# Loading all kv chunks into their own buffers and sharing the pooling between VectorE and TensorE

**Profiler page.** The page is one execution under the profiler, slowest core; times in us unless marked ns, Lnnn a source line. Parts: engine busy times, 40 slices in busy tenths (PEclk is TensorE's granted clock), DMA queues, the critical chain, the costliest instruction groups (busy, mean ns, idle before and its releaser), DMA issues.

```text
span 1673.7 us, 24800 instructions
## 1 busy us (share of the span) xinstructions
PE 1571.0 (94%) x5615; PEld 977.3 (58%) x5615; DVE 1310.5 (78%) x1980; ACT 1410.5 (84%) x2707; POOL 1245.4 (74%) x1352
## 2 busy tenths in 40 slices
PE   2899999999999999999999999999999999999975
PEld 2677767765565555555555555565555655556532
DVE  5667676652888888888888888888888888888886
ACT  2455555545999999999999999999999999999996
POOL 0011111102999999999999999999999999999998
PEclk9899999999999999999999999999999999999999
DMA  8100000000000000000000000000000000000000
GB/s 240 45 26 19 19 19 24 14 1 0 1 7 7 7 7 2 7 7 7 8 0 7 7 8 6 1 7 7 7 2 6 7 7 7 1 6 7 7 7 7
DMA packets 12283, 24.12 MB, mean 14 GB/s; under 512 B 1537, under 2 KB 1681, under 8 KB 11921
## 3 DMA queue, kind: packets, MB, share of 16 engines
q1 hardware_dynamic: 10896, 19.93, 3.8%
q10 hardware_dynamic: 1280, 3.22, 0.6%
HBM read 16.85 MB, written 6.29 MB: 14 GB/s over the span
## 4 chain that ended last, share of the span: by engine, by line
PE 47%; ACT 21%; issue 16%; DVE 8%; POOL 3%; ACTq 1%; DVEq 0%; POOLq 0%
PE banks L721 9%; PE banks L730 9%; PE banks L643 8%; PE banks L555 6%; PE banks L557 6%; PE banks L556 6%; ACT area L386 5%; ACT area L392 4%; DVE area L537 4%; ACT area L367 3%; ACT area L400 3%; PE banks L634 3%; ACT banks L374 2%; DVE banks L524 2%; ACT neg_part L407 1%
## 5 line engine op out<-in xcount | busy, mean ns | idle before, releaser
L252 POOL TENSOR_TENSOR area<-area 128x512 f32<-128x512 f32 x384 | 490.8, 1278 | 63.2 <-ACT area L400 63.1
L245 POOL TENSOR_TENSOR area<-area 128x512 f32<-128x512 f32 x384 | 496.4, 1293 | 42.4 <-issue 7.9
L555 PE MATMUL banks<-x_hi,win_lo 128*128 (+1 forms) x768 | 456.3, 594 | 2.3 <-DVE area L540 1.2
L730 PE MATMUL banks<-area,wout 128*128 128x512 f32 x768 | 401.9, 605 | 29.3 <-POOL area L245 27.3
L516 DVE SCALAR_TENSOR_TENSOR banks<-banks,ab_raw,area 128x512 f32<-128x512 f32 x384 | 291.2, 758 | 172.3 <-POOL area L252 170.5
L721 PE MATMUL banks<-neg_part,wout 128*128 128x512 f32 x768 | 391.9, 592 | 0.0
L524 DVE SCALAR_TENSOR_TENSOR banks<-area,abs_b,banks 128x512 f32<-128x512 f32 x384 | 287.7, 749 | 27.8 <-ACT area L386 26.0
L557 PE MATMUL banks<-x_hi,win_hi 128*128 (+1 forms) x768 | 303.3, 395 | 0.0
L556 PE MATMUL banks<-x_lo,win_hi 128*128 (+1 forms) x768 | 300.0, 391 | 0.0
L540 DVE SCALAR_TENSOR_TENSOR area<-banks,ab_raw,area 128x512 f32<-128x512 f32 x384 | 284.7, 741 | 0.0
L730 PEld LDWEIGHTS banks<-area,wout 128*128 128x128 f32 x768 | 140.8, 190 | 227.2 <-issue 118.1
(11 more groups left out here) (74 smaller groups left out, 1629.7 us busy)
## 6 DMA issues: line engine op xcount, KB each, us to landing
area<-in_kv_dram SPq DMA_DIRECT2D x24, 256.0 KB, 6.0
area<-in_q_dram SPq DMA_DIRECT2D x24, 256.0 KB, 2.6
out_dram<-area SPq DMA_DIRECT2D x24, 256.0 KB, 2.0
area<-in_moe_w_in_dram ACTq DMA_DIRECT2D x2, 1024.0 KB, 11.7
neg_part<-in_w_sr_dram ACTq DMA_DIRECT2D x1, 64.0 KB, 11.9
al_rows<-in_moe_alpha_dram ACTq DMA_DIRECT2D x1, 8.0 KB, 5.4
ab_raw<-in_moe_a_dram ACTq DMA_DIRECT2D x1, 2.0 KB, 7.7
ab_raw<-in_moe_b_dram ACTq DMA_DIRECT2D x1, 1.0 KB, 8.8
```

The source lines that it names most:

```text
L245: nc.gpsimd.tensor_tensor(rational[:, b, :], newton[:, b, :], ratio[:, b, :], ALU.mult).then_inc(s["rat_done"], 1)
L252: nc.gpsimd.tensor_tensor(cubic[:, b, :], sq[:, b, :], lin_p[:, b, :], ALU.mult).then_inc(s["cubic_done"], 1)
L555: nc.tensor.matmul(dst, w[1], x[0], start=start, stop=False)
L730: nc.tensor.matmul(banks[:, ACC2, :], wout2[:, c, :], rational[:, b, :], start=(c == 0), stop=(c == BLOCKS - 1)).then_inc(s["m2_done"], 1)
```

**Starting point.**

| | before |
|---|---|
| time, median of 3 | 1674.95 us |
| profiled execution | 1675.46 us, span 1673.7 us |
| PE, DVE, ACT, POOL busy | 94%, 78%, 84%, 74% |
| granted TensorE clock, mean | 0.992 |

**Reference program.**

```python
kv_pool = kv.reshape(B, H // 4, 4, W // 4, 4, C).mean(axis=(2, 4))   # 384x32 -> 768 keys
k = v = kv_pool.reshape(B, -1, C) @ w_sr
s = (q @ k.transpose(0, 2, 1)) / sqrt(C)
a = exp(s - s.max(-1)); a /= a.sum(-1) + 1e-9
x = a @ v                                                  # 12288 x 128
h = x @ w_in1                                              # 128 -> 2048
x = (max(h, 0) + alpha * min(h, 0)) @ w_out1
h = x @ w_in2
P = a0 + a1*h + a2*h**2 + a3*h**3
Q = 1 + |b0|*|h| + |b1|*h**2
out = (P / (Q + 1e-6)) @ w_out2
```

**Modification.** Before x_hi and x_lo are filled, their memory is used as an area "early" that holds all six kv chunks, w_in1, its transpose and the pooled sums; w_in2 is loaded later, into the memory of wout2. All kv loads are issued at once. VectorE sums 8 of the 16 pixels of a chunk; TensorE adds the other 8 and VectorE's sum by products with the identity, which accumulate in PSUM and come out transposed. Keys are made chunk by chunk and values in two halves. w_in2 is loaded after the values are copied and split after attention; wout1 is scaled at the end of attention, and wout2 is loaded after the split of w_in2.

```diff
+        with nc.sbuf_tensor("early", [P, 2 * tokens], F32) as early:
+            pass
...
-        kv_in = cut(2, PIXELS * P)
-        raw_in = [cut(ff), cut(ff)]
-        w_in1_t = cut(BLOCKS, P)
-
-        w_sr_sb = neg_part[:, 0, 2 * P:3 * P]
-        pooled = neg_part[:, 0, 0:2 * P].rearrange("p (b c) -> p b c", b=2)
+        kv_in = early[:, tokens:2 * tokens].rearrange("p (c n) -> p c n", c=CHUNKS)
+        raw_in = [early[:, tokens // 2:tokens // 2 + ff], wout2.rearrange("p b c -> p (b c)")]
+        w_in1_t = early[:, tokens // 2 + ff:tokens // 2 + 2 * ff].rearrange("p (b c) -> p b c", b=BLOCKS)
+
+        pooled = early[:, 0:keys].rearrange("p (c n) -> p c n", c=CHUNKS)
+        w_sr_sb = early[:, keys:keys + P]
+        q_in = neg_part
...
+        DVE_PIXELS, POOLED, VALUES = 2 * POOL_SIDE, (2, 3, 5, 6, 7, 2), (3, 6)
...
+            sp.dma_start(raw_in[0], w_in1).then_inc(s["ld_in1"], 16)
             for c in range(CHUNKS):
-                after(sp, s["pooled_done"], c - 1)
+                if c == 3:
+                    sp.dma_start(wout1[:], w_out1.rearrange("(b p) c -> p b c", p=P)).then_inc(s["ld_out1"], 16)
                 for r in range(POOL_SIDE):
-                    sp.dma_start(kv_in[:, c % 2, r * POOL_SIDE * P:(r + 1) * POOL_SIDE * P],
-                                 kv_rows[c * key_rows:(c + 1) * key_rows, :, r, :]).then_inc(s[f"ld_kv{c % 2}"], 16)
-            sp.wait_ge(s["lin_ready"], 1)
-            for g in (0, 1):
-                sp.dma_start(q_in[:, g, :], q_groups[g]).then_inc(s[f"ld_q{g}"], 16)
+                    sp.dma_start(kv_in[:, c, r * POOL_SIDE * P:(r + 1) * POOL_SIDE * P],
+                                 kv_rows[c * key_rows:(c + 1) * key_rows, :, r, :]).then_inc(s[f"ld_kv{c}{'aabb'[r]}"], 16)
             sp.wait_ge(s["v_done"], 2)
-            sp.dma_start(wout2[:], w_out2.rearrange("(b p) c -> p b c", p=P)).then_inc(s["ld_out2"], 16)
+            sp.dma_start(raw_in[1], w_in2).then_inc(s["ld_in2"], 16)
             with sp.Fori(0, GROUPS // 2 - 1) as pair:
                 for u in (0, 1):
                     sp.wait_ge(s["qt_ready"], pair * 2 + (1 + u))
                     sp.dma_start(q_in[:, u, :], q_groups[pair * 2 + (2 + u)]).then_inc(s[f"ld_q{u}"], 16)
 
+            sp.wait_ge(s["in2_lo_done"], 1)
+            sp.dma_start(wout2[:], w_out2.rearrange("(b p) c -> p b c", p=P)).then_inc(s["ld_out2"], 16)
             with sp.Fori(0, GROUPS) as g:
...
             attention_steps(act, attention)
+            weight_hi(raw_in[1], win2_hi, "in2")
...
-                dve.wait_ge(s[f"ld_kv{c % 2}"], 16 * POOL_SIDE * (c // 2 + 1))
-                after(dve, s["pooled_t_ready"], c - 1)
-                nc.vector.tensor_reduce(pooled[:, c % 2, :], kv_in[:, c % 2, :].rearrange("p (j c) -> p c j", j=PIXELS),
+                dve.wait_ge(s[f"ld_kv{c}a"], 32)
+                nc.vector.tensor_reduce(pooled[:, c, :],
+                                        kv_in[:, c, 0:DVE_PIXELS * P].rearrange("p (j c) -> p c j", j=DVE_PIXELS),
                                         AX.X, ALU.add).then_inc(s["pooled_done"], 1)
...
+                if isinstance(k, int) and k == GROUPS:
+                    dve.wait_ge(s["cols_done"], 1)
+                    nc.vector.tensor_tensor(wout1[:], wout1[:], one_minus_al[:].unsqueeze(2).broadcast_to([P, BLOCKS, P]),
+                                            ALU.mult).then_inc(s["out1_scaled"], 1)
...
             attention_steps(dve, attention)
+            weight_lo(raw_in[1], win2_hi, win2_lo, "in2")
...
             def pooled_transpose(c):
 
+                dst = banks[:, POOLED[c], 0:P]
+                if c == 4:
+                    pe.wait_ge(s["cols_done"], 1)
+                if c == CHUNKS - 1:
+                    pe.wait_ge(s["pooled_t_copied"], 1)
+                pe.wait_ge(s[f"ld_kv{c}b"], 32)
+                for j in range(DVE_PIXELS, PIXELS):
+                    nc.tensor.matmul(dst, kv_in[:, c, j * P:(j + 1) * P], ident[:], start=(j == DVE_PIXELS), stop=False)
                 pe.wait_ge(s["pooled_done"], c + 1)
-                after(pe, s["pooled_t_copied"], c - 1)
-                nc.tensor.transpose(banks[:, 4 + c % 2, 0:P], pooled[:, c % 2, :], ident[:]).then_inc(s["pooled_t_ready"], 1)
-
-            pooled_transpose(0)
-
-            pe.wait_ge(s["ld_in1"], 16)
...
+            def key_chunk(c):
+
+                if c == 0:
+                    pe.wait_ge(s["ld_wsr"], 16)
+                if c == 3:
+                    pe.wait_ge(s["lin_lo_done"], 1)
+                pe.wait_ge(s["pooled_t_copied"], c + 1)
+                nc.tensor.matmul(banks[:, c // 3, (c % 3) * P:(c % 3 + 1) * P], w_sr_sb, pooled_t[:, c * P:(c + 1) * P],
+                                 start=True, stop=True).then_inc(s["k_ready"], 1)
+                if c % 3 == 2:
+                    for j in range(3):
+                        last = nc.tensor.matmul(banks[:, VALUES[c // 3], (j + 1) * P:(j + 2) * P],
+                                                pooled_t[:, (c - 2 + j) * P:(c - 1 + j) * P], w_sr_sb, start=True, stop=True)
+                    last.then_inc(s["v_ready"], 1)
...
+            turn_in1()
+            pooled_transpose(0)
             queries(0, 0)
-            pe.wait_ge(s["k_lo_done"], 1)
+            pooled_transpose(1)
+            key_chunk(0)
+            pooled_transpose(2)
+            key_chunk(1)
+            linear_weight()
+            for c in range(3, CHUNKS):
+                pooled_transpose(c)
+                key_chunk(c - 1)
+            key_chunk(CHUNKS - 1)
+            pe.wait_ge(s["k_lo_done"], 2)
             pe.wait_ge(s["v_done"], 2)
-            for name in ("lin_lo_done", "in1_lo_done", "in2_lo_done"):
+            attention_steps(pe, attention)
+
+
+            for name in ("in1_lo_done", "lin_lo_done", "out1_scaled"):
                 pe.wait_ge(s[name], 1)
-            attention_steps(pe, attention)
...
-            pe.wait_ge(s["ld_out2"], 16)
...
+                        pe.wait_ge(s["in2_lo_done"], 1)
...
+                        pe.wait_ge(s["ld_out2"], 16)
```

More of the change, by code:

```diff
@@ L104, in build @@
         probs_t = cut(2, GROUP)
-        q_in = cut(2, GROUP)
         used[0] = 0
@@ L123, in build @@
         for name in (
-            "ld_kv0", "ld_kv1", "ld_wsr", "ld_in1", "ld_out1", "ld_in2", "ld_out2", "ld_al", "ld_ab", "ld_q0", "ld_q1", "st_out",
+            *(f"ld_kv{c}{part}" for c in range(CHUNKS) for part in "ab"), "ld_wsr", "ld_in1", "ld_out1", "ld_in2", "ld_out2", "ld_al", "ld_ab", "ld_q0", "ld_q1", "st_out",
             "ident0", "absb_col_done", "al_ready", "ident_ready", "pooled_done", "pooled_t_ready", "pooled_t_copied", "k_ready", "k_hi_done", "k_lo_done",
@@ L268, in _ @@
             nc.scalar.preload_act_table_set("natural_log_exp_and_others")
-            act.dma_start(raw_in[0], w_in1).then_inc(s["ld_in1"], 16)
+            act.dma_start(w_sr_sb, w_sr).then_inc(s["ld_wsr"], 16)
             act.dma_start(al_rows[:], alpha.rearrange("(b p) -> b p", p=P)).then_inc(s["ld_al"], 16)
@@ L272, in _ @@
             act.dma_start(ab_raw[:, 4:6], coef_q.partition_broadcast(P)).then_inc(s["ld_ab"], 16)
-            act.dma_start(wout1[:], w_out1.rearrange("(b p) c -> p b c", p=P)).then_inc(s["ld_out1"], 16)
-            act.dma_start(raw_in[1], w_in2).then_inc(s["ld_in2"], 16)
-            act.dma_start(w_sr_sb, w_sr).then_inc(s["ld_wsr"], 16)
+            for g in (0, 1):
+                act.dma_start(q_in[:, g, :], q_groups[g]).then_inc(s[f"ld_q{g}"], 16)
             def copy_pooled_t(c):
                 act.wait_ge(s["pooled_t_ready"], c + 1)
-                nc.scalar.activation(pooled_t[:, c * P:(c + 1) * P], banks[:, 4 + c % 2, 0:P], ACT.Copy,
+                nc.scalar.activation(pooled_t[:, c * P:(c + 1) * P], banks[:, POOLED[c], 0:P], ACT.Copy,
@@ L281, in copy_pooled_t, with keys_hi, copy_values @@
                                      scale=1.0 / PIXELS).then_inc(s["pooled_t_copied"], 1)
+            def keys_hi(h):
+                act.wait_ge(s["k_ready"], 3 * h + 3)
+                nc.scalar.activation(k_hi[:, h * HALF:(h + 1) * HALF], banks[:, h, 0:HALF], ACT.Copy).then_inc(s["k_hi_done"], 1)
+            def copy_values(h):
+                act.wait_ge(s["v_ready"], h + 1)
+                nc.scalar.activation(values[:, 3 * h:3 * h + 3, :].rearrange("p b c -> p (b c)"), banks[:, VALUES[h], P:4 * P],
+                                     ACT.Copy).then_inc(s["v_done"], 1)
@@ new lines, in in1_transposed, with weight_hi @@
+            def in1_transposed():
+                for n in range(4):
+                    act.wait_ge(s["in1_t_ready"], n + 1)
+                    nc.scalar.activation(w_in1_t[:, 4 * n:4 * n + 4, :].rearrange("p b c -> p (b c)"), banks[:, n % 2, :],
+                                         ACT.Copy).then_inc(s["in1_t_done"], 1)
+            def weight_hi(raw, hi, name):
+                act.wait_ge(s[f"ld_{name}"], 16)
```

(93 more changed lines are left out.)

**Forecast.** TensorE's work was taken to bound the load phase: attention some 9 us earlier, less 1.4 to 1.9 us at the seam, net about 7.5 us, giving 1667.3 us, range 1662.5 to 1671.5.

**Effect.** Run time went down by 0.66%.

The changed kernel takes 1664.61 us (median of 5; four of them lie between 1663.70 and 1664.64, and one, which took 2315.11 us at a mean granted TensorE clock of 0.655, is left out of the comparison). Against 1674.95 us before, the ratio is 0.9934, 95% interval 0.9922 to 0.9947: 10.3 us faster. The profiled execution took 1664.61 us, its span is 1662.8 us.

What follows compares the result with a forecast made beforehand.

Steps and rivals of the forecast that it cites:

- the buffer wait: Load phase: each kv chunk waits for one of two buffers; without this, about 9 MB stream without a stop.
- TensorE would end the phase: Load phase: TensorE, not DMA, ends it near 42 us, with about 34 us of work starting near 7 us.
- the price of one f32 128x128 product: TensorE in the load phase: 0.36 us per product of two passes, nine a chunk making 3.2 us, six chunks 19 us.
- The other mis-sized term: Loads of the load phase: about 9 MB at 260 to 300 GB/s, the last chunk landing near 33 us.
- the predicted start: End of the load phase: attention starts near 43 to 44 us, some 9 us earlier.
- pooling halves on VectorE: Load phase: VectorE's pooling of a kv chunk halves to about 1.8 us.
- moving w_in2 costs 1.4 to 1.9 us at the seam: Between last x_hi copy and first Relu: ScalarE's 1.9 us w_in2 conversion adds 1.4 to 1.9 us to the path.
- The half-clock rival: Load-phase pooling at half TensorE clock: 0.7 us a product, phase ends near 53 us, total 1676.5 us; no separate chance given.

**Why the time fell by 10 us, and where the prediction was right and wrong.**

The main cause: the load phase, which stands in front of everything else, ends about 10 us earlier (attention starts at 42.90 us in one trace and 41.35 in another, instead of 52.72), because the kv loads run without a pause and the engines behind them are at the same time fast enough to follow. Neither half does it alone. On one chip, where the full change gained 10.5 us (1675.61 to 1665.07), six buffers alone in the old kernel gained 2.5 us (1673.07), since VectorE, with all pooling and both weight splits, then worked 24.41 us without a pause up to 46 us. All of the change but the free-running loads gained 4.2 us there (1671.41) and 0.7 us on another chip (1672.79 against 1673.5): the stream had holes, and in the trace the last chunk came to TensorE at 42.40 instead of 36.95 us. The two parts add up to 6.7 us at most; the other 3.8 us or more exist only when both are there.

**That the buffer wait was the thing to remove, and the kernel would be faster: right.** The predicted 1667.3 us is 2.7 above the measured 1664.61, and the range of 1662.5 to 1671.5 held it.

**That TensorE would end the phase: wrong.** The prediction gave TensorE 34 us of work starting near 7 us and so an end near 42; the loads were to be done by 33 us. In a trace of the changed kernel TensorE was busy 25.69 of the 34.27 us up to the start of attention, and it waited for loads before four chunks. The loads ran until about 36 us, and the phase ended with the work behind the last chunk. With holes put back into the loads, and TensorE's work left as it is, the kernel took 6.3 us longer on the same chip. With all pooling taken off TensorE it did not get faster either but took 1667.55 us, though there VectorE had no room left. In the other trace the granted clock fell behind the wait for the fifth chunk, and TensorE came to the last chunk only at 38.61 us instead of 36.95: there its slower pace, not the amount of work, did delay the end by some 1.6 us.

**The term that was mis-sized** is the price of one f32 128x128 product, 0.36 us, taken from a group of 32 passes (two make a product) that took 5.7 us before. The same passes took 3.8 us after the change: 0.24 us per product. The mean of the old group mixed two paces. It started on an engine that had just stood idle for 6 us, and in the last of its microseconds there were 11 passes where the ones before had 7. The product ahead of the group, and stretches inside it, in the kernel before (a stretch's line has its window and length, then busy us of PE, PEld, DVE, ACT and POOL with counts, granted clock, DMA share, GB/s):

```profile
29.47 0.48 PE L568 MATMUL banks<-ident,neg_part 128*128 128x128 f32 x1 [5.98 <-DVE neg_part L419]
...
33.00:34.00 1.00, 1.00 (x7) 1.00 (x7) 1.00 (x1) 0.00 (x0) 0.00 (x0) 1.00 0.99 238
34.00:35.00 1.00, 1.00 (x11) 1.00 (x11) 1.00 (x1) 0.00 (x0) 0.00 (x0) 1.00 1.01 256
```

The pooling products show both paces: 16 passes took 2.02 us where TensorE had been working, and 3.75 after 3.50 us of idling in the run with the waits for two buffers put back. The other mis-sized term is the stream: 9 MB were to land by 33 us, and at some 265 GB/s the loads ended at about 36 us and the last chunk's products began at 36.95. One error made the work too long and the other the loads too short, with no work to follow them; that the predicted start (43 to 44 us) came out close to the measured 41.35 and 42.90 is luck.

**That pooling halves on VectorE: right** (1.91 us instead of 3.58), and the sharing is worth something for a reason that the prediction did not give. VectorE as the only pooler works 24.96 of 25.83 us and sets the end even when the loads are done by 33 us. Undoing the sharing cost 4 to 5 us by the ratios to the kernel before (0.9962, interval 0.9948 to 0.9976, against 0.9934 and 0.9939 for the changed kernel in two other sets of runs) and 2.5 to 2.9 by the times; the intervals touch or overlap a little, so the exact worth is not settled.

**That moving w_in2 costs 1.4 to 1.9 us at the seam of attention and layers: right in place, but not one size.** From the last x_hi copy to the first Relu it was 1.15 us before and is 2.30 after, so the move itself costs 1.15 us. What follows may add to it: in one of the two traces of the changed kernel the granted clock fell behind this wait, and from the first Relu to the tenth it took 17.08 us instead of 15.47, 1.6 us more. The stretch in that trace, and the same work in the other, where the granted clock is 1.00 instead of 0.90:

```profile
362.27:379.35 17.08, 16.44 (x47) 9.25 (x48) 2.29 (x1) 5.37 (x10) 0.00 (x0) 0.90 0.21 62
363.61:379.08 15.47, 14.83 (x47) 8.39 (x48) 2.29 (x1) 5.37 (x11) 0.00 (x0) 1.00 0.23 69
```

Of the six traces that have the conversion at the seam, three show the fall, after the same wait of some 2.3 us; none of the three with the wait of about 1.15 us does. Whether the move pays for itself is not clear of the noise: with w_in2 back in the load phase the wait was halved again, but 1.05 MB more stood in the stream, and the kernel took 1665.75 us, a ratio of 0.9948 to the kernel before on its chip, 1.5 to 2.3 us worse than the full change by the ratios and 0.7 to 1.1 by the times, with overlapping intervals. It had been put on another engine's queue than the kv loads and still held them up: TensorE got the first chunk at 15.00 us instead of 13.07 to 13.49, and the fifth at 35.77 instead of 34.01 to 34.67. The Trainium skill says the same (DMA: Bandwidth & Descriptors, section "Issuing engines are not separate DMA queues"): loads from different issuers run on the same DMA engines and interleave. The trace agrees, by these later chunks.

**What the prediction left out of its sum** is that making keys, values and queries during the loads shortens the tail. With them after the last chunk again the kernel took 1666.95 us, a ratio of 0.9954 to the kernel before on its chip and 2.5 to 3.4 us worse than the full change by the ratios (1.9 to 2.3 by the times), again with overlapping intervals; from the last pooling product to the first score product it was 5.00 us instead of 2.54.

**The half-clock rival: partly seen.** The prediction's slow case had TensorE at half clock through all of the pooling, at 0.7 us a product, and the phase ending near 53 us. Its sum does not give that: 54 products at 0.7 instead of 0.36 us make 34 us of work into some 52, which from 7 us on ends near 59. Of the changed kernel two executions were traced. In both the first chunk's 16 passes ran at about half pace, 3.79 and 3.39 us. Later the granted clock fell to 0.51 in one of them, for one chunk, after TensorE had idled 2.2 us for a load; its 16 passes took 3.43 us, and attention started at 42.90. In the other trace the clock stayed at 1.00 after a wait of 2.1 us, the passes took 2.02, and attention started at 41.35. The Trainium skill (TensorE: Matmul & The Clock Gate, section "What's actually happening") knows two levels, 1.2 and 2.4 GHz, and the lower one as the idle state; the 0.51 and the ratios of 3.43 and 3.79 to 2.02 agree with that. At the lower level a product took 0.43 to 0.47 us, not 0.7.

What stays open: from the start of attention to the end of the span it is 1621.0 us before (1673.7 - 52.72), and 1619.9 and 1623.2 in two executions of the changed kernel. About half of the difference between these two is the fallen clock at the head of the layers (1.6 us). The rest is spread over attention and layers and was not traced further. In the first trace of the changed kernel the earlier start and the seam account for 8.7 us (9.82 - 1.15) of the gain of 10.3 us.

**What to carry to other kernels.**

When a stage reads a stream through a few buffers, ask separately what would bound it if the stream ran freely and what would bound it if the consumers were free; where both are near each other, removing one alone brings little (2.5 and 4.2 us here) and removing both brings more than the sum (10.5 us). Price an instruction from a place where its engine was warm and from one where it had idled, not from a mean over both. A work item that can be done in the shadow of a load (keys of an earlier chunk, the first queries) belongs there. A load that is needed only later can be put behind the ones that are waited for, but count what its work costs where it lands: here the chunks came 1 to 2 us earlier without it, and the seam paid 1.15 us, or 2.8 where the clock fell.

**What the runs showed of the hardware that was not expected.**

The rate of much the same loads differed between executions: some 265 to 275 GB/s in two traces of the changed kernel, 285 with w_in2 added or with keys, values and queries last, 310 with the pooling on VectorE alone; whether the kernel or the execution makes that difference was not tried.

A granted clock of 1.00 can stand where the trace has no record of the clock. In the changed kernel the stretch from 10 to 20 us shows 1.00, yet the first chunk's 16 passes took 3.79 us and the second's 1.95. The trace's first record of the clock begins at 18.0 us, at full speed, just before the second chunk; the 1.00 ahead of it is no measurement, and the passes there have about the pace of the lower level (1.2 GHz). In the kernel before, the first record begins at 33.8 us, where the passes of the linear weight turn from 7 to 11 in a microsecond. The stretch in the changed kernel:

```profile
10.00:20.00 10.00, 8.47 (x47) 8.08 (x48) 4.74 (x5) 4.28 (x8) 0.00 (x0) 1.00 1.07 275
```

The passes of the first and the second chunk in the same timeline:

```profile
13.49 3.79 PE L595 MATMUL banks<-ident,early 128*128 128x128 f32 x16 [0.63 <-DMA early<-in_kv_dram]
...
18.17 1.95 PE L595 MATMUL banks<-ident,early 128*128 128x128 f32 x16
```

TensorE's clock did not answer equal waits equally. At the seam of attention and layers it idled 2.3 us in all six traces that have the w_in2 conversion there; the granted clock then fell to the 1.2 GHz level in three of them and stayed at 1.00 in the other three.
